# Prologue of a gated linear attention ahead of two feed-forward layers: later loads, products of 64 rows, a shared break, and GpSimd's splits behind raised keys

### What is the reference?

```python
for t in range(S):                                  # attention, per batch and head
    state = alpha[t][:, None] * state + k[t][:, None] * v[t][None, :]
    y[t] = q[t] @ state
x = y laid out as (3072, 384)
p = probs / (probs.sum(-1) + 1e-9)
x = sum_e p[:, e:e+1] * (relu(x @ w1[e]) @ w2[e])   # 4 experts, 1024 wide
h = x @ w_in                                        # 2048 wide
out = (h - tanh(h)) @ w_out
```

### What does the change do?

1. Loads in front: the values of unit u are loaded once level 1 of the unit's scores is filled, weight stages 0 to 3 once levels 2 and 3 of units 0 and 1 are; unit 2's keys are loaded after the first stages.
2. Units 0 and 1: the transposed keys come from products of 64 rows with the identity, in a layout that two wide ScalarE copies lay out; y is accumulated in PSUM from products of 64 rows, values times scores (`attend_scores`) and then states times queries (`attend_states`). `join`, `carry_last`, `carry_own` and `swap_totals` are left out for them; the last state is handed to unit 2 by three copies. The paired scores fill 64 columns where they filled 32.
3. From unit 4 on, an even unit's diagonal is done right after `attend` of the odd unit ahead of it. Unit 2's steps start at slot 5 where they started at 4, odd units' 12 slots behind where it was 13, and the step CARRY is gone.
4. GpSimd makes the low parts of weights 0 to 3 after the raised keys of both units; VectorE made two of them.

```diff
-FIRST_STEP = 4
-STAGGER = 13
-DIAGONAL, SCORES, TURN, DELTAS, STATES, CARRY, ATTEND, X_OUT, MOVE = 0, (2, 5, 7), 9, 10, 11, 12, 13, 14, 15
+FIRST_STEP = 5
+STAGGER = 12
+DIAGONAL, SCORES, TURN, DELTAS, STATES, ATTEND, X_OUT, MOVE = 0, (2, 5, 7), 9, 10, 11, 12, 13, 14
...
     for u, first in ((2 * m + 2, FIRST_STEP), (2 * m + 3, FIRST_STEP + STAGGER)):
-        if u < UNITS and (u == AHEAD) <= s - first < STEPS:
+        if u < UNITS and DIAGONAL < s - first < STEPS:
             out.append((u, s - first))
+            if s - first == ATTEND and u + 1 < UNITS:
+                out.append((u + 1, DIAGONAL))
...
+            def scored_level(u, level):
+                sp.wait_ge(filled[own(u)], filled_at(u, 3 + 2 * level))
...
             for u in range(AHEAD):
-                load_values(u)
+                scored_level(u, 1)
+                load_values_first(u)
             for g in range(STAGES):
+                scored_level(g % 2, 2 + g // 2)
                 stage(g)
...
+            def turn_first(u):
+                pe.wait_ge(keys_up[own(u)], levels_of(u))
+                bank_free(u, 14)
+                bank_free(u, 15)
+                for m in range(2 * UC):
+                    for k in range(2):
+                        c = (m // UC * 2 + k) * UC + m % UC
+                        for o, keys, q in crossed(u, c, k):
+                            last = nc.tensor.matmul(fill_bank(u, 14 + k)[o, m * CH:m * CH + CH], keys, ident[q, q],
+                                                    start=True, stop=True)
+                        if m == 2 * UC - 1:
+                            last.then_inc(filled[own(u)], 1)
...
+            def attend_scores(u):
+                pe.wait_ge(picked[own(u)], picks(u) + 2 + 2 * NL)
...
+                            last = nc.tensor.matmul(y_first(u, a, m, hh), values_of(u, a, m, hh),
+                                                    SC[own(u)][token_rows(u, a, hh), c * CH:c * CH + CH],
+                                                    start=(m == 0 and a < 2), stop=False)
+                last.then_inc(scored[own(u)], 1)
+
+            def attend_states(u):
+                pe.wait_ge(rotated[own(u)], NL)
+                pe.wait_ge(stated[own(u)], stated_at(u, states_in(u)))
+                pe.wait_ge(scored[own(u)], 1)
...
+                            last = nc.tensor.matmul(y_first(u, a, m, hh), state_slot(u, m)[q, a * D:a * D + D],
+                                                    paired_queries(u)[q, c * CH:c * CH + CH], start=False,
+                                                    stop=(m == UC - 1 and a >= 2))
...
             def keep_clock(out, n):
+                pe.wait_ge(w_low, 1)
                 for i in range(n):
-                    nc.tensor.matmul(out[:, 0:P], ident[:, :], ident[:, :], start=True, stop=True)
+                    nc.tensor.matmul(out[:, :], RG[0][:, 0:P], RG[0][:, 0:TB], start=True, stop=True)
...
-            turn(0, 0)
-            turn(0, 1)
-            turn(1, 0)
-            turn(1, 1)
+            turn_first(0)
             deltas(0)
+            turn_first(1)
             deltas(1)
-            keep_clock(bank[7], 8)
-            attend(0, 0)
-            attend(0, 1)
-            attend(1, 0)
-            attend(1, 1)
+            attend_scores(0)
+            attend_scores(1)
+            attend_states(0)
+            attend_states(1)
+            keep_clock(bank[1], 6)
             diagonal(AHEAD)
-            pe.wait_ge(stated[1], stated_at(1, states_in(1)))
-            keep_clock(bank[4], 6)
+            keep_clock(bank[1], 6)
...
             for g in range(LEAD):
                 split_high(g)
-            act.wait_ge(zeroed, AHEAD)
-            carry_last(0)
-            swap_totals(0)
-            swap_totals(1)
-            lay(0, 0)
-            lay(0, 1)
-            join(0)
-            carry_own(0)
-            carry_last(1)
-            carry_own(1)
+            for u in range(AHEAD):
+                lay_first(u, 0)
+                lay_first(u, 1)
             high_x(0)
             high_x(1)
             move_first()
+            hand_over()
...
             paired_pick(1, NL - 1)
-            lay(1, 0)
-            lay(1, 1)
             states(0)
             states(1)
-            split_low(2)
-            split_low(3)
             low_x(0)
             low_x(1)
-            pick_diagonal(AHEAD, 0)
-            pick_diagonal(AHEAD, 1)
-            rotate(AHEAD, 0)
...
+                    if m == 0 and s == 1:
+                        pick_diagonal(AHEAD, 0)
+                        pick_diagonal(AHEAD, 1)
+                    if m == 0 and s == FIRST_STEP:
+                        rotate(AHEAD, 0)
...
-            join(1)
-            pool.wait_ge(joined[1], 5)
-            split_low(0)
-            split_low(1)
-            prepare(2, carried_at(1))
-            tabulate(2, 1, 9)
+            for u in range(AHEAD):
+                pool.wait_ge(keys_up[u], NL)
+            for g in range(LEAD):
+                split_low(g)
+            prepare(AHEAD)
+            tabulate(AHEAD, 1, 9)
```

More of the change, by code:

```diff
@@ L124, in picks, with values_at @@
     return counted(u, 2 + 2 * NL, 38)
+def values_at(u):
+    return sum(48 if v < AHEAD else 16 for v in same_set(u) + [u])
 def tabs(u):
@@ L160, in carried_at, with joined_at, laid_at, token_half @@
 def carried_at(u):
-    return 8 * (turn_of(u) + 1)
+    return 8 * turn_of(u)
+def joined_at(u):
+    return 5 * turn_of(u)
+def laid_at(u, n):
+    return n + 1 if u < AHEAD else 2 + 8 * (turn_of(u) - 1) + 4 * n + 4
+def token_half(u, a, hh):
+    return 1 - hh if u < AHEAD and a % 2 else hh
+def state_half(u, a, hh):
+    return hh if u >= AHEAD and a % 2 else 1 - hh
 def staged_at(g):
@@ L403, in fill_bank @@
             if k < 2:
-                return h_bank[k] if u == AHEAD else (lent(u, DIAGONAL), spare)[k]
+                return bank[4 + k] if u == AHEAD else (lent(u, DIAGONAL), spare)[k]
             if k < 14 and (k - 2) % 4 < 2:
@@ L436, in state_slot, with state_rows, token_rows, values_of @@
         def state_slot(u, c):
-            n = c + own(u) * UC if 0 < c < UC else (4 * (u % 2) if c == 0 else 4 * ((u + 1) % 2))
+            if u == AHEAD - 1 and c == UC:
+                n = 2 * UC
+            else:
+                n = c + own(u) * UC if 0 < c < UC else (4 * (u % 2) if c == 0 else 4 * ((u + 1) % 2))
             return ST[:, n * PG * D:(n + 1) * PG * D]
-        def state_rows(hh, odd):
-            at = CH * hh if odd else CH * (1 - hh)
+        def state_rows(u, a, hh):
+            at = CH * state_half(u, a, hh)
             return slice(at, at + D)
+        def token_rows(u, a, hh):
+            return slice(CH * token_half(u, a, hh), CH * token_half(u, a, hh) + CH)
+        def values_of(u, a, m, hh):
+            at = (a * UC + m) * VW + D * hh
+            return VS[own(u)][token_rows(u, a, hh), at:at + D]
+        def high_tiles(u):
+            return slice(0, 3, 2) if u < AHEAD else slice(0, 2)
+        def first_tile(u):
+            return 1 if u < AHEAD else 2
         def carried_to(u, hh, odd):
@@ L478, in load, with load_values_first @@
                              .rearrange("a p n -> p a n")).then_inc(done, 16)
+            def load_values_first(u):
+                b, r = divmod(u, UPB)
+                dst = VS[own(u)][:, :].rearrange("p (a odd n) -> p a odd n", odd=2, n=UC * VW)
+                src = v_d[b * PG:b * PG + PG, :, r * UC * VW:(r + 1) * UC * VW]
+                src = src.rearrange("(a odd) p n -> p a odd n", odd=2)
+                sp.dma_start(dst[:, :, 0], src[:, :, 0]).then_inc(v_in[own(u)], 16)
+                for half in range(2):
+                    sp.dma_start(dst[CH * half:CH * half + CH, :, 1],
+                                 src[CH * (1 - half):CH * (2 - half), :, 1]).then_inc(v_in[own(u)], 16)
             def load_values(u):
@@ L493, in move_first @@
             def move_first():
-                for j in (2, 0, 1):
+                for j in (1, 0, 2):
                     for u in range(AHEAD):
-                        sp.wait_ge(x_low[u], 2 if j == 2 else 3)
+                        sp.wait_ge(x_low[u], 2 if j == 1 else 3)
                     dst, src = to_move_first(j, 0)
@@ L586, in _ @@
             attention(0, SCORES[1] + 1)
-            attention(0, TURN + 1)
             sp.wait_ge(prob_laid, 1)
@@ L596, in _ @@
                 stage(g + STAGES)
+            attention(0, TURN + 1)
             attention(0, ATTEND + 1)
@@ L628, in emptied @@
                 elif k < 16:
-                    pe.wait_ge(laid[own(u)], 8 * n + 4 * (k - 13))
+                    pe.wait_ge(laid[own(u)], laid_at(u, k - 14))
                 elif k < 18:
@@ L729, in paired_scores @@
                         for o, keys, q in crossed(u, c, k):
-                            last = nc.tensor.matmul(fill_bank(u, 2 + 2 * level + k)[o, m * PW:m * PW + PW], keys,
```

(72 more changed lines are left out.)

154 lines of the change are left out of this document (70 added, 84 removed).

### What does the profiler show before the change?

How to read it: one execution, slowest core, us unless ns; L and a number is a source line. 1 busy time by engine, 2 the same in 40 slices (tenths; PEclk the granted TensorE clock), 3 DMA queues, 4 the chain that set the end, 5 groups by cost and what they waited for, 6 DMA issues and landing times.

```text
span 1361.4 us, 26618 instructions
## 1 busy us (share of the span) xinstructions
PE 1332.6 (98%) x10589; PEld 1130.9 (83%) x10589; DVE 862.2 (63%) x1698; ACT 569.1 (42%) x1063; POOL 282.6 (21%) x270
## 2 busy tenths in 40 slices
PE   5799999999999999999999999999999999999999
PEld 5778788988888898888898888899888889888888
DVE  6985856966664966565785665595656477333385
ACT  1435356832333741414762323474141476111185
POOL 4766762003331001313000324000132000000000
PEclk9999999999999999999999999999999999999999
DMA  7399788766566656565656656755655465655552
GB/s 230 103 347 307 261 287 290 290 230 225 184 223 224 201 191 219 189 222 191 233 186 202 208 191 218 242 176 193 224 192 180 163 222 186 213 199 191 189 189 87
DMA packets 104683, 289.23 MB, mean 212 GB/s; under 512 B 9936, under 2 KB 64304, under 8 KB 104560
## 3 DMA queue, kind: packets, MB, share of 16 engines
q1 hardware_dynamic: 104128, 287.22, 62.8%
q10 hardware_dynamic: 432, 0.31, 0.1%
HBM read 242.61 MB, written 42.52 MB: 209 GB/s over the span
## 4 chain that ended last, share of the span: by engine, by line
PE 92%; POOL 3%; DVE 2%; issue 2%; DMA 1%; ACT 0%; SPq 0%; DVEq 0%; POOLq 0%; ACTq 0%
PE bank L816 15%; PE bank L817 14%; PE bank L818 14%; PE bank L847 9%; PE bank L848 9%; PE bank L849 9%; PE bank L874 5%; PE bank L872 5%; PE bank L873 5%; PE bank L710 3%; PE bank L768 1%; PE bank L688 1%; PE bank L730 1%; PE bank L740 1%; PE bank L754 1%
## 5 line engine op out<-in xcount | busy, mean ns | idle before, releaser
L1048 ACT ACTIVATE HH<-GG 128x512 fp32r<-128x512 f32 x192 | 121.1, 631 | 606.3 <-PE bank L849 463.3
L816 PE MATMUL bank<-XB,RG 128*128 128x512 f32 x864 | 344.2, 398 | 3.7 <-ACT RG L1040 3.4
L817 PE MATMUL bank<-XB,RG 128*128 128x512 f32 x864 | 338.7, 392 | 0.0
L818 PE MATMUL bank<-XB,RG 128*128 128x512 f32 x864 | 338.4, 392 | 0.0
L1293 DVE SCALAR_TENSOR_TENSOR GG<-bank,PB 128x512 f32<-128x512 f32 x192 | 134.6, 701 | 318.0 <-PE bank L818 318.0
L847 PE MATMUL bank<-HH,RG 128*128 128x512 f32 x576 | 224.3, 389 | 0.2 <-DVE HL L1299 0.2
L848 PE MATMUL bank<-HH,RG 128*128 128x512 f32 x576 | 224.2, 389 | 0.0
L849 PE MATMUL bank<-HL,RG 128*128 128x512 f32 x576 | 224.1, 389 | 0.0
L1497 POOL TENSOR_TENSOR KU<-KU,TOT 128x256 f32<-128x256 f32 x80 | 61.5, 796 | 677.7 <-PE bank L710 677.7
L816 PEld LDWEIGHTS bank<-XB,RG 128*128 128x128 f32 x864 | 162.1, 188 | 41.1 <-ACT RG L1040 3.5
L818 PEld LDWEIGHTS bank<-XB,RG 128*128 128x128 f32 x864 | 162.2, 188 | 34.8
(11 more groups left out here) (121 smaller groups left out, 1687.5 us busy)
## 6 DMA issues: line engine op xcount, KB each, us to landing
RG<-scratch SPq DMA_DIRECT2D x240, 768.0 KB, 4.3
scratch<-RG SPq DMA_DIRECT2D x48, 768.0 KB, 5.0
VS<-vp SPq DMA_DIRECT2D x11, 768.0 KB, 5.8
WS<-w SPq DMA_DIRECT2D x32, 192.0 KB, 3.4
PB<-probs SPq DMA_DIRECT2D x6, 1024.0 KB, 8.5
AU<-qka SPq DMA_DIRECT2D x11, 512.0 KB, 5.3
R<-qka SPq DMA_DIRECT2D x11, 512.0 KB, 5.5
KU<-qka SPq DMA_DIRECT2D x11, 512.0 KB, 5.4
```

What stands on the lines that cost most here:

```text
L816: nc.tensor.matmul(out, w1(g, 0, kt), x_part(m, 0, kt), start=(kt == order[0]), stop=False)
L817: nc.tensor.matmul(out, w1(g, 0, kt), x_part(m, 1, kt), start=False, stop=False)
L818: last = nc.tensor.matmul(out, w1(g, 1, kt), x_part(m, 0, kt), start=False, stop=(kt == order[-1]))
L1048: nc.scalar.activation(HH[:, h_slot(g)], GG[:, h_slot(g)], ACT.Copy).then_inc(high, 1)
```

### How long did it take before?

| | |
|---|---|
| median of 3 runs | 1364.48 us (1362.29 to 1365.5) |
| profiled execution | 1363.26 us, span 1361.4 us |
| TensorE (PE) busy | 1332.6 us, 98% |
| VectorE (DVE) busy | 862.2 us, 63% |
| ScalarE (ACT) busy | 569.1 us, 42% |
| GpSimd (POOL) busy | 282.6 us, 21% |
| chain that ended last | PE 92%, POOL 3%, DVE 2%, issue 2%, DMA 1% |
| PE busy in 0 to 10, 10 to 20, ... 60 to 70 us | 2.33, 7.59, 5.59, 9.67, 8.04, 7.33, 7.28 us |
| PE busy from 260 to 1260 us | 999.8 of 1000 us |
| granted TensorE clock | 1.00 in every stretch read |

### What was predicted before the run?

TensorE, all but always busy from about 63 us, plus its first mixture product's start were taken to set the time; 3.5 + 1.5 - 1 + 0.7 = 4.7 us off 1364.5 gave 1359.8 us, range 1355.0 to 1364.5.

### Did it help?

Slower: a run takes 1.3% more time than it did.

The changed kernel takes 1382.3 us (median of four runs, 1381.12 to 1383.79) against 1364.38 us: 1.0134 times the time before, 95% interval 1.0116 to 1.0151. It is 17.9 us slower, where 4.7 us faster was forecast. The span of the profiled execution is 1380.0 us, of the one before 1361.4 us.

The account below looks back on a forecast made before the run.

Parts of the forecast that it names:

- the predicted 59.2: Start of the mixture's first 128x512 product: claimed at about 59.2 us instead of 62.72, 3.5 us earlier.
- a shared break: Diagonals done right after the odd unit's attend: sharing a break four times was estimated to gain 0.7 us.
- Holding the loads back: Paired scores: of 4.8 us TensorE lost there in four stops, 1.5 us counted as gained, since later loads can stop it again.
- The shorter chain of copies: Ahead of the first product: fewer copies, weight splits off VectorE; x split at about 56.5 us, first product 3.5 us earlier.
- new stops: TensorE in prologue: extra small matmuls of turn_first and two passes of attend need more instructions, charged 1 us.
- The named way to lose: TensorE's unexplained stops return in full and the fifth slot waits for GpSimd's split: adding 3 to 5 us, 1367 us; slower 0.07.

### Why was the prediction wrong?

**Main cause.** The kernel became 17.9 us slower through two single places. With unit 2's key load issued early again it took 1370.1 us in place of 1382.3, 12.2 us less (13.8 by the ratios to the kernel before); with unit 4's diagonal besides put back into a break of its own it took 1364.1 us, another 6.0 us less (5.5 by the ratios), and was level with the kernel before (ratio 0.9993, 0.9982 to 1.0004). All else in the change came to nothing on balance.

**The step that failed first: loads were priced only as stops of TensorE.** The prediction said of the loads that, held back, they could stop TensorE again, and counted a gain of 1.5 us. It did not follow what waits for each load. The diff put the load of unit 2's keys behind weight stages 4 to 7 and the move of x in SyncE's queue. The move waits for x, so SyncE issued nothing from 49.2 to 59.4 us, and the keys' load came at 66.5 us where the products that need it could have run at 60; those products stand ahead of the first product of the mixture in TensorE's order. TensorE idled 10.8 us and the first product started at 75.0 us, not at the predicted 59.2 (before: 62.7). That one line, moved in the kernel before, cost 14.6 us there.

**The second: a shared break was counted as 0.7 us gained.** For the three diagonals of later blocks the sum was about right: with only unit 4's apart the kernel was 0.8 us faster than with all four apart (1364.1 against 1364.8 us, intervals overlapping). Unit 4's cost about 6 us. Ahead of the last low parts of the mixture in block 0 it kept VectorE busy for 7.2 us; the same work took 4.3 us one block later, where GpSimd was idle instead of splitting weights. TensorE waited 2.9 us, then ran at a lower granted clock (0.83 over 10 us), and waited another 1.1 us for weights at the start of block 1; all three went with unit 4's diagonal apart.

**Holding the loads back: the direction was right.** With the values and first weight stages issued at once again, the kernel was 1.5 us slower in one setting (within noise) and 3.0 us in the other. The predicted gain was 1.5 us.

**The shorter chain of copies: not gained as it stood.** The predicted 3.5 us less for x did not appear: the split of x ended at 60.08 us, as before (60.16), where 56.5 was forecast. A stop of TensorE of 5.7 us in the middle of `attend_scores` took its place; 1 us was charged for new stops. Behind the stop TensorE worked at a granted clock of 0.50 until 57 us (before: 1.00), which the prediction had at nothing. The stop's length is tied to the 1 MB of probabilities in flight: with that transfer moved to the front it was 0.2 to 1.6 us with the other loads still held back, 2.7 to 5.7 us with the transfer left where it was.

**What the idea was worth.** With the probabilities moved to the front and the two other mends the first product started at 60.9 us and the kernel took 1360.9 us (ratio 0.9973, 0.9963 to 0.9983), 4.5 us faster than its companion runs of the kernel before, 3.7 by the ratio. That this is close to the 4.7 us forecast is in part luck. The start came 1.9 us earlier, not 3.5, and TensorE's granted clock was 0.50 from 44 to 52 us; and the new place of the probabilities was no part of the change. In the kernel before that place alone cost 1.9 us.

**The named way to lose** was these stops coming back and the fifth slot waiting for GpSimd's split, at 3 to 5 us together. A stop did come back, but the fifth slot did not wait, and neither is what made the kernel slower than before: the 12.2 us and the 6.0 us are other causes, neither of which the prediction named.

**Open.** That the stops are late instruction loads is a reading. For it speaks that they stand ahead of the same instructions of TensorE in run after run (963 and 2499 above all, counting weight loads and matmuls), whole multiples of 256 apart, and that they are longest while the DMA engines are full; no run shows the load itself. Why VectorE is slower beside GpSimd was read from rows and not tried alone. What the half clock in the attention's second part costs was not tried either.

### What carries over to other kernels?

When a diff moves a DMA issue, find in the trace the first instruction that needs its data, and what stands behind that instruction in its engine's order. Then look at what the issuing engine has to wait for in front of it: SyncE works in order, and one move that waited for its data held the keys' load for 10.2 us, about as long as all twenty small weight loads took to issue. Judge a moved step by what its slowest engine does in that very slot, here VectorE at the end of block 0 beside a busy GpSimd, not by the same step in a later block. And when a change loses, undo its parts one at a time: two small places made a loss of 17.9 us out of a change that was level without them, and 4.5 us faster with a third mend.

### What did the hardware show that was not expected?

TensorE can stop for 5.7 us amid independent small matmuls, with nothing that the profile names, while a 1 MB transfer fills the DMA engines (shares of 0.96 to 1.17); without that transfer the stop at the same place was 0.2 to 2.4 us. Counted in weight loads and matmuls, such a stop stood ahead of number 2499 in all eleven kernels with these products, and the other long ones a whole multiple of 256 earlier. On VectorE, two products of 128x256 took 3.01 us beside a busy GpSimd and 1.19 us beside an idle one, and the low parts, with both inputs in SBUF, a median of 1.56 against 0.68 us, while an operation of the same width that reads PSUM kept 0.69 us.
